# Ending a fused attention and expert kernel without GpSimd's drain

## The chip, the cores and the metric

The kernel runs on one core of one Trainium2 chip. The metric is the device time of one execution in microseconds (us); the time of a kernel is the median of several runs.

## The reference

`setup_inputs()` gives q, k, v (4 batches, 8 heads, 768 positions, 64 wide), 8 memory keys and values, and two sets of weights. Cut to what is computed:

```python
x = attention(q, k, v, mem_k, mem_v)      # chunks of 32 queries, 16 keys before, 8 behind, 8 memory keys
h = x @ w_in                              # x: 3072 tokens x 512, w_in: 512 x 1024
s = h * softmax(h)
x = (layer_norm(s) * g_ln) @ w_out        # 3072 x 512
logits = x @ w_gate                       # 8 experts
e = argmax(logits)
gate = softmax(logits)[e] * sigmoid(x @ w_output_gate)[e]
out = gate * (relu(x @ w1[e]) @ w2[e])    # each token by its own expert alone
```

All of it is float32.

## The kernel before

The program is one block with an instruction stream for each of the five engines, written by hand and tied together by named semaphores.

The first stage runs over 24 blocks of 128 tokens (attention, the first expert layer, the logits of the routing) and stores each block's rows of x and logits in a DRAM tensor (`x2_dram`, x_rows in the trace). Then the tokens are sorted by expert, and the second stage runs over tiles of 128 tokens that all belong to one expert. The number of tiles depends on the data and is held in a register: `last_tile` loads the number of the last one, and `walk_c` runs the tiles in a loop and calls `ending` with the last tile, once for an even and once for an odd one, of which one branch runs.

For each tile GpSimd's stream does three things. `gather` (DMA at L631) fetches the tile's 128 rows from DRAM by an indirect DMA into one of two buffers `xs`. `quads_x` (L643) copies these rows within the chip's memory by four DMAs into `x_quads`, from which VectorE transposes them; each of the four adds 16 to the semaphore `x_quads_s`. The first four tiles (`ROWS_BY_PE = 4`) go without `quads_x`. `scatter` (L653) writes a tile's 128 result rows `ys_even` or `ys_odd` to the output by an indirect DMA, which adds 16 to `sca_s[0]` or `sca_s[1]` when it has landed. A step of the walk issues the gather and the copies for the tile three ahead and the scatter for the tile two behind, and gathers go on past the last tile; the last two scatters are issued by `ending`.

SyncE's stream ends by waiting for all scatters by their semaphores (L549, L550). GpSimd's stream ends with `ending`. Then the block closes.
Of the kernel before, what the change touches and what calls it, by code (L numbers as in the profile page):

```python
# [58 lines left out]
QUADS = P // 32  # L59
BY_PE = 3  # L60
ROWS_BY_PE = 4
# [26 lines left out]
def at_least(eng, sem, value):  # L88

    if isinstance(value, int) and value <= 0:  # L90
        return
    eng.wait_ge(sem, value)

def build(nc, q_in, k_in, v_in, w_in, wout_t_in, g_in, gates_in, experts_in, const_in, const_bf_in, x2_dram, out):
    with ExitStack() as ctx:  # L96
        def sem(name):
            return ctx.enter_context(nc.semaphore(name))
# [255 lines left out]
        x_quads_s = sem("x_quads_placed")  # L354
# [15 lines left out]
        out_ps_s = sem("expert_out_done")  # L370
        ys_s = [sem(f"result_ready{n}") for n in range(2)]

        block = ctx.enter_context(nc.Block())

        def walk_a(eng, step):

# [17 lines left out]
        def last_tile(eng):  # L394

            eng.wait_ge(tbl_s, 2)
            return eng.value_load(expert_tbl[0:1, 2, 0:1], min_val=E - 1 - LEAST, max_val=NTILE - 1 - LEAST)
# [156 lines left out]
        def _(pool):  # L554
# [91 lines left out]
            def scatter(t):  # L646

                at_least(pool, sca_s[t.par], t.half * 16)
                nc.gpsimd.tensor_copy(rows_out[:, t.par:t.par + 1], row_tbl[:, bass.ds(t.i, 1)]).then_inc(row_out_s, 1)
                pool.wait_ge(row_out_s, t.i + 1)  # L650
                pool.wait_ge(ys_s[t.par], t.half + 1)
                pool.sem_inc(issued_s, 1)
                nc.gpsimd.indirect_dma_start(  # L653
                    out=out, out_offset=bass.IndirectOffsetOnAxis(ap=rows_out[:, t.par:t.par + 1].bitcast(U32), axis=0),
                    in_=ys[t.par][:, :], in_offset=None,
                    bounds_check=NTOK - 1, oob_is_err=False).then_inc(sca_s[t.par], 16)
# [23 lines left out]
            def ending(t):  # L680
                scatter(t + -1)
                scatter(t)

            last = last_tile(pool)
            gather(At(0, 3))
            gather(At(0, 4))
            quads_x(At(0, 4))
            scatter(At(0, 0))
            walk_c(pool, last, step, ending)

# [1094 lines left out]
```

## Time and profile before

| | us |
|---|---|
| median of 3 runs | 707.28 |
| lowest and highest of them | 706.56, 708.86 |
| span of the profiled execution | 711.2 |
| the profiled execution's own time | not given apart from its span |

The span reaches from the first to the last instruction of the program. The execution that was profiled is another one than the three timed runs.
### The profile page before, as it was taken

The numbers are of one execution on the slowest core, as the hardware profiler recorded it, in microseconds if no ns is written. First come the engines' busy times: TensorE is split into PE (matmuls) and PEld (weight loads), VectorE is DVE, ScalarE is ACT, GpSimd is POOL, SyncE is SP. The second block draws the span as 40 slices with busy tenths as digits, with TensorE's granted clock in tenths as the row PEclk, the third lists the DMA queues.
The fourth block names the chain that finished last, engine by engine and source line by source line (L and its number), as shares of the span: only waits on it lengthen the run. The fifth ranks groups of instructions, "written<-read, shape, count | busy, mean of one in ns | idle before, by whom it ended". The sixth has DMA issues, their size and how long they took to land.

```text
span 711.2 us, 16483 instructions
## 1 busy us (share of the span) xinstructions
PE 676.8 (95%) x5070; PEld 580.4 (82%) x5071; DVE 497.9 (70%) x804; ACT 350.4 (49%) x783; POOL 239.2 (34%) x490
## 2 busy tenths in 40 slices
PE   7798989999999999999999889999999999899985
PEld 6677889898999989989987677888888888688863
DVE  5777798888888888887736638546677757595342
ACT  3554656656656656655424435224463636262220
POOL 3112434554411211211302434544444444353451
PEclk9899999999999999999999999999999999999997
DMA  9906997788676676642254779856979897835430
GB/s 317 326 25 141 224 249 183 198 213 211 161 196 147 159 196 149 151 135 66 66 181 120 216 212 247 220 109 172 275 183 285 211 259 215 227 101 117 107 84 32
DMA packets 69366, 125.97 MB, mean 177 GB/s; under 512 B 10574, under 2 KB 43598, under 8 KB 69200
## 3 DMA queue, kind: packets, MB, share of 16 engines
q1 hardware_dynamic: 43872, 84.62, 43.8%
q0 software_dynamic: 9616, 24.33, 11.4%
q10 hardware_dynamic: 15840, 16.52, 10.8%
q8 instruction: 22, 0.36, 0.2%
q14 instruction: 16, 0.13, 0.1%
HBM read 74.05 MB, written 14.09 MB: 124 GB/s over the span
## 4 chain that ended last, share of the span: by engine, by line
PE 78%; DVE 6%; DMA 5%; issue 4%; ACT 3%; ACTq 2%; POOL 1%; SPq 1%; DVEq 0%; POOLq 0%
PE banks L1427 70%; PE banks L1463 3%; DMA x_quads<-xs 2%; PE banks L1445 2%; ACT prob L721 1%; ACTq L832 1%; DMA q_sb<-q_t 1%; DVE hmax L1052 1%; DMA xs<-x_rows,rows_now 1%; DVE banks L1040 1%; DVE uT_lo L1035 1%; PE banks L1578 1%; DMA u_quads<-u_sb 1%; DMA prob_quads<-prob 0%; ACT rT_hi L843 0%
## 5 line engine op out<-in xcount | busy, mean ns | idle before, releaser
L1427 PE MATMUL banks<-slots_hi_lo,rT_hi 128*128 128x512 f32 x464 | 144.9, 394 | 2.5 <-DVE rT_lo L1239 2.4
L1427 PE MATMUL banks<-slots_hi_lo,xsT_hi 128*128 128x512 f32 x464 | 127.3, 397 | 7.6 <-issue 4.9
L1427 PEld LDWEIGHTS banks<-slots_hi_lo,xsT_hi 128*128 128x128 f32 x464 | 88.0, 191 | 28.3 <-issue 10.2
L1427 PEld LDWEIGHTS banks<-slots_hi_lo,rT_hi 128*128 128x128 f32 x464 | 87.5, 190 | 21.7 <-issue 3.2
L1427 PE MATMUL banks<-slots_hi_lo,rT_lo 128*128 128x512 f32 x232 | 91.0, 392 | 0.0
L1427 PE MATMUL banks<-wout_hi,uT_hi 128*128 128x264 f32 x384 | 81.4, 293 | 2.5 <-DVE probT L1031 1.3
L643 POOL DMA_DIRECT2D x_quads<-xs x112 | 63.5, 572 | 48.0 <-DMA xs<-x_rows,rows_now 38.1
L1427 PE MATMUL banks<-wout_hi,uT_lo 128*128 128x264 f32 x384 | 78.0, 285 | 0.0
L1427 PE MATMUL banks<-wout_lo,uT_hi 128*128 128x264 f32 x384 | 78.0, 285 | 0.0
L1427 PE MATMUL banks<-slots_hi_lo,xsT_lo 128*128 128x512 f32 x232 | 72.7, 395 | 0.0
L1239 DVE TENSOR_TENSOR rT_lo<-banks,rT_hi 128x1024 fp32r<-128x1024 f32 x29 | 35.5, 1225 | 49.0 <-ACT rT_hi L843 46.8
L1427 PEld LDWEIGHTS banks<-wout_hi,uT_hi 128*128 128x128 f32 x384 | 60.7, 189 | 7.4 <-DVE probT L1031 1.6
L1427 PE MATMUL banks<-win_hi,xT_hi 128*128 128x512 f32 x192 | 61.2, 401 | 3.3 <-DVE xT_lo L1083 1.8
L1373 DVE TENSOR_TENSOR slots_hi_lo<-raw_w,slots_hi_lo 128x1024 fp32r<-128x1024 f32 x56 | 64.3, 1207 | 0.0
L825 ACT ACTIVATE r_sb<-banks 128x1024 f32<-128x1024 f32 x26 | 26.7, 1027 | 75.3 <-PE banks L1427 53.8
L721 ACT ACTIVATE prob<-banks,smax 128x96 f32<-128x96 f32 x168 | 54.5, 350 | 16.2 <-DVE smax L1014 15.1
L575 POOL TENSOR_TENSOR rwork<-sqsum,roots 128x1 f32<-128x1 f32 x24 | 4.6, 190 | 171.0 <-ACT e_sb L762 168.4
L1427 PE MATMUL banks<-win_lo,xT_hi 128*128 128x512 f32 x192 | 60.1, 395 | 0.0
L1427 PE MATMUL banks<-win_hi,xT_lo 128*128 128x512 f32 x192 | 60.1, 395 | 0.0
L1427 PEld LDWEIGHTS banks<-wout_lo,uT_hi 128*128 128x128 f32 x384 | 59.6, 188 | 0.0
L1427 PEld LDWEIGHTS banks<-wout_hi,uT_lo 128*128 128x128 f32 x384 | 59.3, 189 | 0.0
L769 ACT ACTIVATE uT_hi<-banks 128x1024 fp32r<-128x1024 f32 x24 | 24.7, 1028 | 67.2 <-DVE banks L1040 66.2
(183 smaller groups left out, 1236.5 us busy)
## 6 DMA issues: line engine op xcount, KB each, us to landing
raw_w<-experts SPq DMA_DIRECT2D x56, 512.0 KB, 5.3
r_quads<-r_sb ACTq DMA_DIRECT2D x104, 128.0 KB
u_quads<-u_sb SPq DMA_DIRECT2D x88, 128.0 KB, 3.4
v_sb<-v_win SPq DMA_DIRECT2D x24, 384.0 KB, 4.9
k_sb<-k_win SPq DMA_DIRECT2D x22, 384.0 KB, 3.8
prob_quads<-prob SPq DMA_DIRECT2D x63, 128.0 KB, 3.8
x_quads<-xs POOLq DMA_DIRECT2D x112, 64.0 KB
x_rows<-x SPq DMA_DIRECT2D x24, 264.0 KB, 2.1
```

The lines of the kernel that those rows point to most:

```text
L643: pool.dma_start(x_quads[a * 32:(a + 1) * 32, :], xs[t.par][:, a * (DM // QUADS):(a + 1) * (DM // QUADS)]).then_inc(x_quads_s, 16)
L721: last = nc.scalar.activation(by_stripe[:, :, u, :], score_ps[:, u * P:u * P + KEYS].rearrange("p (b j) -> p b j", b=STRIPES), ACT.Exp, sc ...
L769: nc.scalar.activation(uT_hi[b.par][:, :], turn_ps, ACT.Copy).then_inc(uhi_s, 1)
L825: nc.scalar.activation(r_sb[:, :], h_ps, ACT.Relu).then_inc(relu_s, 1)
L832: act.dma_start(r_quads[t.par][a * 32:(a + 1) * 32, :], r_sb[:, a * (DF // QUADS):(a + 1) * (DF // QUADS)]).then_inc(r_quads_s, 16)
L1035: nc.vector.tensor_tensor(uT_lo[b.par][:, :], turn_ps, uT_hi[b.par][:, :].bitcast(F32), ALU.subtract).then_inc(ulo_s, 1)
L1040: return nc.vector.transpose(turn_ps.rearrange("p (c j b) -> p b c j", c=KF, b=QUADS), quads[:, :].rearrange("p (b c i) -> p b c i", b=QUA ...
L1239: nc.vector.tensor_tensor(rT_lo[t.par][:, :], turn_ps, rT_hi[t.par][:, :].bitcast(F32), ALU.subtract).then_inc(rtlo_s, 1)
L1373: nc.vector.tensor_tensor(slot[:, EW + hi:EW + hi + CH], raw[part][:, c * CH:(c + 1) * CH], slot[:, hi:hi + CH].bitcast(F32), ALU.subtract ...
L1427: ins = mm(o, lhs, rhs(part, k, n), start=(k == first and lhs is not None and part == 0 and parts == (0, 1)), stop=(k == final and parts = ...
L1445: last = mm(ps[c * UNIT:(c + 1) * UNIT, u * P:u * P + KEYS], q_sb[b.par][rows, a, c * UNIT:(c + 1) * UNIT], k_sb[b.par][rows, a, c, :], st ...
L1463: last = mm(attn_ps[half * D:(half + 1) * D, a * P + c * UNIT:a * P + (c + 1) * UNIT], v_sb[b.par][0:KEYS, c, a * P + half * D:a * P + (ha ...
```

## The change

The block is opened with `no_gpsimd_drain=True`, so that it closes without a DRAIN on GpSimd; the other engines keep theirs. In `ending`, GpSimd gets a wait behind the last scatter, for the count that `x_quads_s` has when all copies of `quads_x` have landed.

```diff
-        block = ctx.enter_context(nc.Block())
+        block = ctx.enter_context(nc.Block(no_gpsimd_drain=True))
...
             def ending(t):
                 scatter(t + -1)
                 scatter(t)
+                pool.wait_ge(x_quads_s, (t + (4 - ROWS_BY_PE)).i * QUADS * 16)
```

`QUADS` is 4, and `(t + 0).i` is the number of the last tile.

## Rows read from the trace of the kernel before

**Rows 1.** The page: span, busy time by engine, chain that ended last.

```profile
span 711.2 us, 16483 instructions
...
PE 676.8 (95%) x5070; PEld 580.4 (82%) x5071; DVE 497.9 (70%) x804; ACT 350.4 (49%) x783; POOL 239.2 (34%) x490
...
PE 78%; DVE 6%; DMA 5%; issue 4%; ACT 3%; ACTq 2%; POOL 1%; SPq 1%; DVEq 0%; POOLq 0%
```

**Rows 2.** Chain of waits from 702 us on: start us, length us, what.

```profile
701.89 0.69 PE banks L1427 x3
...
702.70 0.76 DVE ys_even L1381
...
704.29 1.09 POOLq L96
```

**Rows 3.** Busy time by stretch: bounds, us and instructions by engine, clock, DMA.

```profile
core 0: us, PE busy (x) PEld busy (x) DVE busy (x) ACT busy (x) POOL busy (x), PEclk, DMA share, GB/s
...
705.40:707.00 1.60, 0.00 (x0) 0.00 (x0) 0.00 (x0) 0.00 (x0) 0.00 (x0) 0.50 0.23 87
707.00:711.20 4.20, 0.00 (x0) 0.00 (x0) 0.00 (x0) 0.00 (x0) 0.00 (x0) 0.50 0.00 0
```

**Rows 4.** Instructions of line L96: ns shortest/median/longest, first and last start us.

```profile
L96 POOLq EVENT_SEMAPHORE  x2: 17/17/17, 711.0 to 711.1; - x2
L96 ACTq DRAIN  x1: 891/891/891, 694.7 to 694.7; - x1
L96 PEldq DRAIN  x1: 3908/3908/3908, 698.7 to 698.7; - x1
L96 DVEq DRAIN  x1: 574/574/574, 702.9 to 702.9; - x1
L96 POOLq DRAIN  x1: 6646/6646/6646, 704.3 to 704.3; - x1
L96 SPq DRAIN  x1: 7/7/7, 707.3 to 707.3; - x1
L96 SPq EVENT_SEMAPHORE  x1: 17/17/17, 711.1 to 711.1; - x1
```

**Rows 5.** GpSimd's timeline at the end: start us, length us, operation, idle before.

```profile
691.42 2.27 POOL L643 DMA_DIRECT2D x_quads<-xs  x4
...
704.36 1.03 POOL L653 DMA_INDIRECT out<-ys_even,rows_out  x1 [4.55 <-DVE ys_even L1381]
```

**Rows 6.** Line L653 from 700 us on: its DMA's time to landing.

```profile
DMA to landing us min/median/max: 2.6/2.6/2.6
```

**Rows 7.** Instructions of line L550, SyncE's waits for the scatters.

```profile
L550 SPq EVENT_SEMAPHORE  x2: 17/17/17, 707.0 to 707.2; - x2
```

**Rows 8.** Instructions of line L1777, the barrier at the kernel's start.

```profile
L1777 POOLq EVENT_SEMAPHORE  x2: 17/17/17, 0.7 to 0.7; - x2
...
L1777 POOLq DRAIN  x1: 168/168/168, 0.5 to 0.5; - x1
L1777 POOL MEMSET const-uint8-127<- x1: 100/100/100, 0.5 to 0.5; 128x1 uint8 x1
L1777 SPq EVENT_SEMAPHORE  x1: 17/17/17, 0.8 to 0.8; - x1
```

**Rows 9.** DMAs that GpSimd issues: count, KB each, median us to landing.

```profile
x_quads<-xs POOLq DMA_DIRECT2D x112, 64.0 KB
...
stage<-experts POOLq DMA_DIRECT2D x8, 512.0 KB, 5.5
...
xs<-x_rows,rows_now POOLq DMA_INDIRECT x32, 3.5
out<-ys_even,rows_out POOLq DMA_INDIRECT x15, 2.8
out<-ys_odd,rows_out POOLq DMA_INDIRECT x14, 3.2
```

**Rows 10.** DMA from 693.2 to 699 us: busy tenths in 40 slices; queues.

```profile
DMA  9203900930000000002000000000000000000000
...
q14 instruction: 1, 0.01, 0.5%
```

**Rows 11.** Register and branch instructions of GpSimd at lines L404 and L409.

```profile
L404 POOLq COMPARE_BRANCH  x5: 45/45/50, 692.6 to 694.0; - x5
L404 POOLq ALU_OP  x3: 32/32/35, 692.6 to 694.0; - x3
...
L409 POOLq FUSED_REGOPS  x2: 44/47/50, 693.0 to 693.7; - x2
```

## The prediction

> **What bounds the kernel now.** I read the page first. The span is 711.2 us; TensorE is busy for 95% of it and carries 78% of the chain that ended last [rows 1]. So nearly all the time is matmul work that no line of the diff touches. The diff touches the last microseconds alone, and from here on I read only those.
>
> The chain of waits shows how the kernel ends: the last matmuls, the last result written by VectorE at 702.70, then GpSimd's handing out of the last scatter, put down to the block's end, from 704.29 for 1.09 us, to about 705.4 [rows 2]. Behind that piece the chain has no more, though the span runs 5.8 us further. Those 5.8 us are what there is to explain.
>
> The table by stretch shows what is busy in them. From 705.4 to 707.0 only the DMA engines are (23%); from 707.0 to 711.2 nothing is: all five engines are at 0.00 and the DMA share is 0.00 [rows 3]. The last 4.2 us are therefore neither arithmetic nor transfer.
>
> The instructions of the block's end (all at one line, L96) show what they are [rows 4]. Every engine has a DRAIN there. ScalarE's begins at 694.7, TensorE's at 698.7 and lasts 3.9 us, VectorE's begins at 702.9 and lasts 0.57, SyncE's begins at 707.3 and lasts 7 ns. GpSimd's begins at 704.3 and lasts 6646 ns: it ends at 710.95. After it come GpSimd's two EVENT_SEMAPHOREs at 711.0 and 711.1 and one on each other engine at 711.1, and the span ends. So four engines have reported by 707.3, and all wait for GpSimd to 710.95.
>
> Is GpSimd's DRAIN waiting for something that must come? The last scatter begins at 704.36 and leaves GpSimd at 705.39 [rows 5]; it lands 2.6 us after its start, at 707.0 [rows 6]. SyncE waits for the same landing and passes both its waits at 707.0 and 707.2 [rows 7]. Of the 6.65 us of DRAIN, 2.7 us (704.3 to 707.0) cover the scatter; the other 3.95 us run with all the data in place and nothing moving.
>
> **What the change removes.** It removes that DRAIN from GpSimd's end. The end of the block then is set by the next one late, which is SyncE: it waits for every scatter by name and reports at 707.3. The steps after a report are read off GpSimd's own: 710.95 to the end of the span at 711.2 is 0.25 us. The barrier at the kernel's start bears this out: GpSimd's DRAIN begins at 0.5, lasts 168 ns, its semaphores are at 0.7 and the others' at 0.8 [rows 8]. New end: 707.3 + 0.25 = 707.55. Saved: 711.2 − 707.55 = 3.65 us.
>
> What else could then be late? TensorE's DRAIN ends at 698.7 + 3.9 = 702.6, VectorE's at 703.5, ScalarE's at 695.6 [rows 4]: all before SyncE. GpSimd's sequencer does not stand still while its engine hands out a scatter: the DRAIN was begun at 704.3, the scatter at 704.36 [rows 4, 5]. A semaphore instruction put there can do the same.
>
> **What the change adds.** One wait on GpSimd behind the last scatter, for all x_quads transfers. Its value is the number of the last tile times 64; tiles are counted by two kinds of scatter, 15 and 14, so the last is 28 and the value 1792, which is 112 transfers at 16 [rows 9]. The last four of them are handed out from 691.42 to 693.69 [rows 5]. Their packets end some 1.3 us into the stretch from 693.2 (nine slices of 0.145 us), about 694.5, and no packet but one of instructions follows in it [rows 10]. The semaphore stands at its value some 10 us before GpSimd asks for it, so the wait ends at once. Its price is that of working out the value: two or three register instructions at 32 to 50 ns [rows 11] and 17 ns of semaphore, 0.1 to 0.2 us. They come after 704.2, so they end by 704.4 and lie under the 2.9 us until SyncE reports. Nothing stands behind them on GpSimd's queue but the barrier. If that cover were gone they would cost 0.2 us, one twentieth of the saving. Below nothing is excluded too: a wait that was met long before brings nothing forward.
>
> No DMA is moved, added or taken away, and nothing before 704.2 changes on any queue.
>
> **The one unknown.** Everything hangs on whether the 3.95 us of DRAIN that follow the landing are paid in a timed run, and vanish. The profiled span, 711.2, is 3.9 us above the median of 707.28 and 2.3 above the highest run (708.86); the profile does not show what lies around its span. So one profiled run alone can't say that the timed runs have this tail at full length. I bound it by rows of the same engine. Low end: GpSimd's DRAIN at the kernel's start, 168 ns, which ends with the MEMSETs ahead of it [rows 8]; with such a tail the end would be set by SyncE already, and the change would be worth 0. High end: the row itself, 3.65 us. The two DRAINs differ in what went before: none of GpSimd's DMAs stands ahead of the first, and 112 + 8 + 32 + 15 + 14 = 181 ahead of the last [rows 9]. That makes 22 ns for each if the tail is bookkeeping over them, which is an estimate from these rows and would not depend on being profiled. I take the high end, as the row is of this very instruction at this very place.
>
> The Trainium skill speaks against it. PSUM — Partial Sum Buffer (Engine vs sequencer instructions) says that a drain waits for its engine to go fully idle; read alone, this lets the DRAIN end with the scatter's landing, SyncE's report at 707.3 would be the bound before and after, and the sum would be 0 instead of 3.65. The trace disagrees on the tail: the instruction stays 3.95 us after the last landing [rows 3, 4, 6].
>
> Sum: 707.28 − 3.65 = 703.6 us, 0.52% faster. About 0.3%, 2.1 us here, is what a measurement of this kernel can tell from no change.
>
> **The rivals.**
>
> *The job is put off, not dropped, or the tail is the profile's.* What GpSimd does in those 3.95 us may have to be done before the next run can start; whatever runs behind the block would then do it after 707.55, and a time that counts what lies around the span stays where it is. A tail that only a profiled run has gives the same result. For it: the engine was at work on something of its own, not on a transfer, and the profile exceeds the median by just about the tail. Against it: the trace holds no record behind the span, and the 181 DMAs stand ahead of the DRAIN in a timed run as in a profiled one. Time: 707.3, with 706.2 to 708.4 as its own range. In the changed kernel the profiled span would still fall to 707.5. Beside it: VectorE: DVE Perf Modes (The DRAIN you can't avoid) tells of DRAINs that the runtime itself puts on all five engines ahead of and behind a kernel; one behind this kernel could take over the job. No run here shows one.
>
> *The job costs more later.* If GpSimd takes it up only behind the barrier and pays the whole DRAIN there, 6.65 us, instead of the 3.95 that follow the landing, the end comes at 707.55 + 6.65 = 714.2, 3.0 us later than now: 710.3 us, 0.4% slower. It decides from 3.65 + 2.1 = 5.8 us of work behind the barrier. Against it: of the 6.65 us, 2.7 were waiting for a scatter that will have landed by then.
>
> *Another wait takes its place.* Were the wait's value one that is reached only late, GpSimd would still be last. The count of 1792 and the packets' end at 694.5 exclude it, short of a register value gone wrong, which would not end at all. I give it no share of its own.
>
> **How the numbers follow.** Forecast, 3.65 us saved: 0.62, own range 702.6 to 704.7 (1 us either way, as the runs before lie 0.7 and 1.6 us around their median). Put off or the profile's own: 0.31. Costs more later: 0.07. The first is faster by over 0.3%, the second within it, the third slower. The predicted time is 703.6. The range has to reach the second case to leave out no more than 2 in 10: 702.6 to 707.9.
>
> **What would show it.** In the profile after: no DRAIN of GpSimd at the block's end; its first EVENT_SEMAPHORE right behind SyncE's report, within 0.1 us; no stretch over 0.5 us after the last landing in which nothing is busy; a span of 707.5 if all before is as in this trace, or in any case an end 0.55 us behind the last scatter's landing where it now is 4.2 behind. The scatter's start, now 0.9 us after VectorE's last result ends (702.70 + 0.76 to 704.36), should stay [rows 2, 5]. The prediction is wrong if the span shrinks by 3.6 and the time does not (the job was put off), if another engine's DRAIN reports after SyncE, or if a DRAIN of GpSimd is still there.

## The result

The changed kernel is faster: ratio to the kernel before 0.994, 95% interval 0.9924 to 0.9957, from 14 runs of each (medians 705.49 and 708.92 us). That is 3.0 to 5.4 us; the forecast was 3.65. A repetition on another occasion gave 0.9956 (0.9936 to 0.9976). The 14 runs of before have a higher median than the three that stood ahead of the prediction, so the absolute 703.6 came out low by 1.9 us. The difference came out near the forecast: 3.4 us between the two medians, 4.3 by the ratio.

The instructions of the block's end after (columns as in [rows 4]):

```profile
L96 SPq EVENT_SEMAPHORE  x2: 17/17/17, 700.5 to 700.6; - x2
L96 POOLq EVENT_SEMAPHORE  x2: 17/17/17, 700.5 to 700.6; - x2
L96 ACTq DRAIN  x1: 901/901/901, 687.8 to 687.8; - x1
L96 PEldq DRAIN  x1: 3913/3913/3913, 691.8 to 691.8; - x1
L96 DVEq DRAIN  x1: 591/591/591, 696.0 to 696.0; - x1
L96 SPq DRAIN  x1: 7/7/7, 700.4 to 700.4; - x1
```

GpSimd has no DRAIN any more. SyncE's, at 700.4, is the last, and GpSimd's first semaphore instruction follows at 700.5, where before it stood 3.7 us behind SyncE's report [rows 4]. Three more rows give the rest of the end: VectorE's last result in the chain of waits, GpSimd's timeline with the last scatter, and that scatter's time to landing.

```profile
695.82 0.76 DVE ys_even L1382
...
697.47 1.03 POOL L653 DMA_INDIRECT out<-ys_even,rows_out  x1 [4.56 <-DVE ys_even L1382]
...
DMA to landing us min/median/max: 2.6/2.6/2.6
```

The scatter starts 0.9 us behind the end of VectorE's result (696.58), as before. It lands at 697.47 + 2.6 = 700.1, and the span ends at 700.7: 0.6 us later, where before it was 4.2 [rows 3, 6]. The stretch in which nothing is busy has shrunk from 4.20 us [rows 3] to this:

```profile
700.10:700.70 0.60, 0.00 (x0) 0.00 (x0) 0.00 (x0) 0.00 (x0) 0.00 (x0) 0.50 0.00 0
```

**The spans differ by more than the end.** 711.2 − 700.7 = 10.5 us, but the end gives 3.6 of them. The rest lies ahead of the last scatter (704.4 and 697.5), and a table by stretch shows what it is. Before:

```profile
0.00:26.00 26.00, 19.70 (x251) 17.24 (x253) 16.64 (x21) 10.83 (x14) 9.39 (x14) 0.87 0.95 331
26.00:351.10 325.10, 315.93 (x3164) 283.10 (x3163) 270.29 (x429) 195.57 (x530) 86.53 (x236) 1.00 0.64 165
351.10:600.00 248.90, 243.58 (x1248) 200.82 (x1247) 153.65 (x266) 111.39 (x183) 99.51 (x169) 0.99 0.76 204
600.00:704.40 104.40, 97.58 (x413) 79.26 (x411) 57.30 (x89) 32.59 (x58) 42.79 (x73) 0.97 0.46 123
```

After, with bounds at the same places in the program (26 us, the first gather, some 0.5 us behind the start of the 19th scatter, the last scatter):

```profile
0.00:26.00 26.00, 20.60 (x266) 18.37 (x267) 16.36 (x21) 10.84 (x14) 9.43 (x14) 1.00 0.95 334
26.00:349.40 323.40, 313.39 (x3150) 280.80 (x3149) 271.24 (x429) 195.77 (x530) 86.29 (x235) 1.00 0.65 165
349.40:596.00 246.60, 242.17 (x1250) 199.87 (x1250) 153.61 (x266) 111.38 (x183) 99.98 (x169) 1.00 0.75 206
596.00:697.50 101.50, 95.55 (x411) 77.66 (x409) 57.29 (x89) 32.49 (x58) 42.67 (x73) 0.98 0.49 126
```

The last column but two is TensorE's granted clock. Length times what is missing to 1.00 gives 26 × 0.13 + 248.9 × 0.01 + 104.4 × 0.03 = 9.0 us before and 101.5 × 0.02 = 2.0 us after: 7.0 us, against 6.9 found. Part by part the sum fits less well. Up to the first gather the clock would cost before 3.4 us and before is 1.7 us behind; in the next stretch it is 2.5 against 2.3, in the last 1.1 against 2.9. That the totals agree to 0.1 us is partly luck. Narrower stretches of before show where the clock was low:

```profile
16.00:24.00 8.00, 5.69 (x43) 4.65 (x44) 5.30 (x7) 6.37 (x9) 4.16 (x3) 0.65 1.06 358
408.00:413.00 5.00, 2.92 (x9) 2.30 (x10) 1.67 (x3) 0.49 (x3) 2.49 (x5) 0.80 1.06 326
606.00:611.00 5.00, 2.47 (x7) 1.67 (x7) 3.92 (x5) 1.48 (x4) 1.02 (x3) 0.79 1.07 240
```

By the starts of its gathers, before is 1.7 us behind after at 386 us, 4.2 at 423, 3.5 to 5.3 from there to 611, and 6.9 from 633 on, so the lag grows around these stretches. So the profiled execution of before had more time at the lower of TensorE's two levels (1.2 and 2.4 GHz), and by these rows that part of the 10.5 is a difference between two executions and not the change's. Single runs of one kernel lie up to 9 us apart here. The clock has a part in that, too: in one set of 23 runs the longest took 712.98 us at a mean granted clock of 0.983 and the shortest 705.77 us at 0.993. So only ratios over many runs are read below.

### The profile page after: what moved, and what is told of

Read it like the earlier page. It is cut to its first block, busy times and chain, and to the rows that moved or that the text cites. A ratio compares the mean times of both kernels' runs of the same rounds, so it can differ in the third digit from the quotient of the medians.

```text
span 700.7 us, 16487 instructions
## 1 busy us (share of the span) xinstructions
PE 671.7 (96%) x5070; PEld 576.7 (82%) x5071; DVE 498.5 (71%) x804; ACT 350.5 (50%) x783; POOL 239.4 (34%) x490
## 4 chain that ended last, share of the span: by engine, by line
PE 79%; DVE 7%; DMA 4%; issue 4%; ACT 3%; ACTq 1%; SPq 1%; POOL 0%; DVEq 0%; POOLq 0%
PE banks L1428 71%; PE banks L1464 3%; PE banks L1446 2%; DMA r_quads<-r_sb 1%; ACT prob L722 1%; DMA q_sb<-q_t 1%; DMA x_quads<-xs 1%; DVE hmax L1053 1%; ACTq L833 1%; DVE banks L1041 1%; DVE uT_lo L1036 1%; PE banks L1579 1%; DMA u_quads<-u_sb 1%; DMA prob_quads<-prob 0%; ACT rT_hi L844 0%
## 5 line engine op out<-in xcount | busy, mean ns | idle before, releaser
L1428 PE MATMUL banks<-slots_hi_lo,xsT_hi 128*128 128x512 f32 x464 | 124.9, 391 | 5.8 <-issue 3.9
L1428 PEld LDWEIGHTS banks<-slots_hi_lo,xsT_hi 128*128 128x128 f32 x464 | 86.4, 188 | 25.9 <-issue 8.4
```

Of the source, the lines that this page charges most:

```text
L1428: ins = mm(o, lhs, rhs(part, k, n), start=(k == first and lhs is not None and part == 0 and parts == (0, 1)), stop=(k == final and parts = ...
```

## The experiments

**The wait alone, the drain alone.** First the two halves of the diff, each by itself.

```diff
 e1_wait_alone
-        block = ctx.enter_context(nc.Block())
+        block = ctx.enter_context(nc.Block())              # drain kept
+                pool.wait_ge(x_quads_s, (t + (4 - ROWS_BY_PE)).i * QUADS * 16)
 e2_drain_alone
+        block = ctx.enter_context(nc.Block(no_gpsimd_drain=True))    # and no added wait
```

> The added wait alone, with GpSimd's drain kept. If the gain is the drain's tail, nothing moves: time within 0.3% of before, GpSimd's DRAIN at the end about 6.6 us long and ending 3.9 us after the last scatter's landing. If the wait, or the way it shifts the code, has a part in the gain, the time falls or rises by over 0.3%.

Measured: 1.0017 (0.9997 to 1.0036), no difference that can be told. The end is that of before:

```profile
L96 POOLq DRAIN  x1: 6562/6562/6562, 702.5 to 702.5; - x1
L96 SPq DRAIN  x1: 7/7/7, 705.4 to 705.4; - x1
```

> The drain left out without the added wait. If the gain is the drain's tail, the time is that of the change: 0.5% below before (3.65 us), with the end of the span about 0.55 us behind the last scatter's landing. If the wait matters, it differs from the change by over 0.3%.

Measured: 0.9947 (0.9926 to 0.9968). The wait costs and brings nothing that can be told; the drain alone gives the gain of the change.

**A drain between the last two scatters.** If the time after the landing is bookkeeping, it can be done earlier; if it is the price of a drain, it can't.

```diff
 e3_drain_before_last
             def ending(t):
                 scatter(t + -1)
+                nc.gpsimd.drain()
                 scatter(t)
```

> The block's drain kept, and a second drain put on GpSimd between the last two scatters, where GpSimd waits for VectorE's result anyway. If the tail is bookkeeping over the DMAs issued since the last drain (22 ns each, 181 of them before, 1 here), the last DRAIN ends within 0.3 us of the landing, the second one takes the 4 us beside TensorE's work, and the time is within 0.3% of the changed kernel (0.5% below before). If the tail is a fixed price of a drain behind a scatter, the last DRAIN still ends 3.9 us after the landing and the time is that of before or longer.

Measured: 0.9969 (0.9949 to 0.9988), half of the gain. The rows are the added drain (L682), the block's (L96), SyncE's waits, and GpSimd's timeline:

```profile
L682 POOLq DRAIN  x1: 6734/6734/6734, 693.9 to 693.9; - x1
...
L96 POOLq DRAIN  x1: 2785/2785/2785, 702.0 to 702.0; - x1
...
L550 SPq EVENT_SEMAPHORE  x2: 17/17/17, 704.7 to 704.9; - x2
...
700.89 0.18 POOL L649 COPY rows_out<-row_tbl 128x1 int32 x1 [5.73 <-issue]
702.07 1.03 POOL L653 DMA_INDIRECT out<-ys_even,rows_out  x1 [1.00 <-POOL rows_out L649]
```

The last DRAIN, with a single DMA since the one before, ends at 702.0 + 2.785 = 704.8; the scatter landed at 704.7. The tail of 3.95 us is gone, so it is not a fixed price of draining behind a scatter. The added DRAIN, with 180 DMAs ahead of it, took the long time in its place, until 700.6, and this was too late: VectorE's last result was ready at 699.1 (its instruction ran from 698.34 for 0.75), and 0.9 us of preparation after that, as before, would have put the scatter at 700.0. It began at 702.07, 2.1 us late. That is about the missing half, and it is a mistake in my expectation, which gave the added DRAIN 4 us and not 6.7.

**More DMAs.** The estimate of 22 ns for each of all 181 can be tested by number.

```diff
 e4_more_dmas
-                pool.dma_start(stage, experts_in[0, :, bass.ds(c * CH, CH)]).then_inc(pool_in, 16)
-                pool.wait_ge(pool_in, c * 16 + 16)
+                for n in range(8):
+                    pool.dma_start(stage[:, n * P:(n + 1) * P], experts_in[0, :, bass.ds(c * CH + n * P, P)]).then_inc(pool_in, 16)
+                pool.wait_ge(pool_in, c * 128 + 128)
 e8_copies_halved
-                for a in range(QUADS):
+                for a in range(2 * QUADS):
...
+                                   xs[t.par][a % 2 * 64:a % 2 * 64 + 64, ...]).then_inc(x_quads_s, 16)
```

> GpSimd's eight loads of expert 0 in the first stage are cut into eight pieces each, so that 237 of its DMAs stand ahead of the last DRAIN instead of 181. By bookkeeping at 22 ns each the DRAIN ends 5.2 us after the last landing; by a fixed price 3.9 us after it; if only the most recent DMAs count, 3.9 us too.

> Each of the four copies of a tile's gathered rows cut into two of half the rows, so that a step issues ten of GpSimd's DMAs instead of six, with the same bytes; 293 stand ahead of the last DRAIN. If the walk goes over at most some 68 DMAs whatever their size, the DRAIN still takes 5.5 us after the last hand-out. If the list is bounded by the rows or bytes in it, it holds up to ten sixths as many DMAs and the DRAIN takes up to 9 us.

In each pair of rows the DRAIN and the last hand-out, first with 237 DMAs in all (e4):

```profile
L96 POOLq DRAIN  x1: 6646/6646/6646, 702.1 to 702.1; - x1
...
702.20 1.03 POOL L654 DMA_INDIRECT out<-ys_even,rows_out  x1 [4.75 <-DVE ys_even L1382]
```

then with 293, ten in each step in place of six (e8):

```profile
L96 POOLq DRAIN  x1: 6139/6139/6139, 709.9 to 709.9; - x1
...
709.95 1.01 POOL L654 DMA_INDIRECT out<-ys_even,rows_out  x1 [4.74 <-DVE ys_even L1382]
```

From the end of the hand-out to the end of the DRAIN it is 708.75 − 703.23 = 5.5 us with 237, 716.04 − 710.96 = 5.1 with 293, and 710.95 − 705.39 = 5.6 before, with 181 [rows 4, 5]. More DMAs, early or late, smaller or not, don't lengthen it: the DRAIN of e4 ends 3.9 us behind SyncE's wait for the last landing (704.9), where 22 ns for each had 5.2. The estimate of 22 ns over all of them is wrong, and a list that is bounded by rows or bytes, which had up to 9 us for e8, does not fit either. Why e8's is 0.5 us shorter is open. Each of the two kernels was timed once (710.78 us, and 718.03 with more to hand out in each step).

**Drains at measured distances.**

```diff
 e5_drains_spaced
             def step(t):
+                if not isinstance(t.i, int) and t.off == 0:
+                    for n in (8, 12, 18, 26):
+                        with pool.If(t.i == n):
+                            nc.gpsimd.drain()
                 gather(t + 3)
 e6_drain_each_step
             def step(t):
+                nc.gpsimd.drain()
                 gather(t + 3)
```

> The block's drain kept, and a drain put ahead of the steps of tiles 8, 12, 18 and 26, so that 53, 24, 36 and 48 of GpSimd's DMAs lie between one DRAIN and the one before, and 20 ahead of the last. Measured from the end of the last hand-out before it, the DRAIN took 5.55 us in all kernels with 181 or 237 DMAs ahead of it, and 5.47 with one DMA fewer on its list. Theory L, a walk over the DMAs still listed at 0.08 us each, up to some 68: 4.3, 2.0, 3.0, 3.9 and 1.6 us, none shorter than the landing of what was handed out last (1.5 to 3 us). Theory K, a fixed price of 5.5 us once more than one DMA stands on the list: 5.5 us at all five. Theory M, 22 ns for each DMA since the last drain: 1.2, 0.5, 0.8, 1.1 and 0.4, so that only the landings show.

The four added DRAINs, in order, and the block's; then what was busy in the four stretches that they cover:

```profile
L676 POOLq DRAIN  x1: 5707/5707/5707, 461.5 to 461.5; - x1
...
L676 POOLq DRAIN  x1: 8138/8138/8138, 504.9 to 504.9; - x1
...
L676 POOLq DRAIN  x1: 7565/7565/7565, 573.9 to 573.9; - x1
...
L676 POOLq DRAIN  x1: 3973/3973/3973, 660.1 to 660.1; - x1
...
L96 POOLq DRAIN  x1: 3568/3568/3568, 702.7 to 702.7; - x1
```

```profile
461.50:467.20 5.70, 5.70 (x27) 4.73 (x26) 3.43 (x7) 1.40 (x4) 0.00 (x0) 1.00 0.42 70
504.90:513.00 8.10, 8.10 (x36) 6.51 (x36) 4.26 (x9) 1.93 (x5) 0.10 (x1) 1.00 0.94 225
573.90:581.50 7.60, 7.60 (x36) 6.28 (x35) 4.21 (x8) 2.15 (x5) 0.00 (x0) 1.00 1.04 270
660.10:664.10 4.00, 4.00 (x19) 3.30 (x19) 1.77 (x3) 1.28 (x4) 0.00 (x0) 1.00 0.72 149
```

The second and third fell where the DMA engines were full (shares 0.94 and 1.04). The length of these four is not all work, as each began right behind the hand-out of four copies. Cut where the last packet of those copies ended, the first and the fourth look like this; behind them come the only queue that moves anything in the fourth's second part, which is not q0, GpSimd's, and SyncE's waits at the end:

```profile
464.40:467.20 2.80, 2.80 (x14) 2.33 (x13) 1.83 (x6) 0.00 (x0) 0.00 (x0) 1.00 0.00 0
...
660.90:664.10 3.20, 3.20 (x16) 2.66 (x15) 0.97 (x1) 1.28 (x4) 0.00 (x0) 1.00 0.81 154
...
q10 hardware_dynamic: 546, 0.49, 80.8%
...
L550 SPq EVENT_SEMAPHORE  x2: 17/17/17, 705.5 to 705.7; - x2
```

So with 53 DMAs since the last DRAIN 2.8 us of the 5.7 follow the last packet, and with 48 it is 3.2 of 4.0. These are upper bounds of the work behind the landing, as a landing comes some time after the last packet (0.7 us in e6, at 418.3 after 417.6). With 20 the landing itself is on record: 705.4 (scatter at 702.82, 2.6 us), and the DRAIN ends at 706.3, 0.9 us behind it.

So it is no fixed price (K). Nor is it 22 ns each, hidden by the landings (M), or 0.08 us each beside them (L): by both the DRAIN with 20 would have ended with the landing. It grows with the number of DMAs since the last drain, and here the work follows the landing. The time since the last drain is not what counts: the 53 were spread over 461 us, the 48 over 79, and the parts behind the packets are alike.

> The block's drain kept, and a drain at the head of every step of GpSimd's second stage, so that six DMAs lie between two of them and eight ahead of the last. By L or M every DRAIN ends with the landing of the last copies (within 0.2 us), the last one too, and the span ends 0.6 us after the last landing. By K each takes 5.5 us, and GpSimd, which has 4 to 5 us free in a step, falls behind: the time rises by 10 us or more.

```profile
L673 POOLq DRAIN  x27: 1976/2556/8098, 400.0 to 724.0; - x27
...
L96 POOLq DRAIN  x1: 3089/3089/3089, 743.5 to 743.5; - x1
L96 SPq DRAIN  x1: 7/7/7, 746.5 to 746.5; - x1
```

With six DMAs each, the median DRAIN is 2.6 us, where K wanted 5.5. How much of that is work shows where the landing is on record. The rows are one such DRAIN, the last copy ahead of it and its time to landing, and SyncE's waits at the end:

```profile
L673 POOLq DRAIN  x1: 3345/3345/3345, 415.3 to 415.3; - x1
...
L643 POOL DMA_DIRECT2D x_quads<-xs x1: 548/548/548, 415.6 to 415.6; - x1
...
DMA to landing us min/median/max: 2.7/2.7/2.7
...
L550 SPq EVENT_SEMAPHORE  x2: 17/17/17, 746.2 to 746.5; - x2
```

The copy lands at 418.3 and the DRAIN ends at 418.6, 0.3 us behind it, with six DMAs on its list. The last one, with eight, ends at 746.6, 0.4 us behind its landing at 746.2, beside SyncE's report. L and M had 0.2 us at most. With 1 or 2, 6, 8 and 20 DMAs the work behind the landing is thus 0.1, 0.3, 0.4 and 0.9 us: by these rows some 0.04 us for each DMA, an estimate.

The one run took 748.51 us, 39 us more than before: a drain at the head of each step makes GpSimd wait for the copies of that step to land ahead of the next gather. A part of the 39 us may be TensorE's clock, whose mean was 0.972 in this run and 0.99 in most runs of before. I had tied such a loss to K alone; a cheap drain in a loop is dear by what it waits for.

**The drain ahead of both last scatters.** Here nothing is left out, the work is only put where GpSimd has time.

```diff
 e7_drain_first_of_ending
             def ending(t):
+                nc.gpsimd.drain()
                 scatter(t + -1)
                 scatter(t)
```

> The block's drain kept, and a drain put ahead of the last two scatters, where GpSimd has 3.6 and then 4.5 us of waiting. By L or M it takes the bookkeeping off the end: the last but one scatter is handed out about 1 us later, the last one when it was before, the last DRAIN ends within 0.3 us of the landing, and the time is that of the change (0.5% below before), though nothing is left out. By K the last DRAIN keeps its 5.5 us and the time is that of before.

Measured: 0.9922 (0.9901 to 0.9942). The rows are the added DRAIN, the block's end, SyncE's waits and GpSimd's timeline:

```profile
L681 POOLq DRAIN  x1: 5381/5381/5381, 691.7 to 691.7; - x1
...
L96 POOLq DRAIN  x1: 2834/2834/2834, 701.6 to 701.6; - x1
...
L550 SPq EVENT_SEMAPHORE  x2: 17/17/17, 704.3 to 704.5; - x2
...
698.99 1.03 POOL L653 DMA_INDIRECT out<-ys_odd,rows_out  x1 [0.98 <-POOL rows_out L649]
...
701.65 1.03 POOL L653 DMA_INDIRECT out<-ys_even,rows_out  x1 [1.43 <-DVE ys_even L1382]
```

The added DRAIN takes 5.4 us until 697.1, with 179 DMAs ahead of it, its last hand-out over since 691.0 and no packet of GpSimd's queue after 691.9. The last scatter still starts when VectorE's result releases it (701.65); only the one before comes later, at 698.99, some 3 us and not 1, which delays nothing that follows. The block's DRAIN ends at 704.4, with the landing at 704.3.

**Both once more, on one chip.** The ratio of this kernel lay below that of the change, so I ran the two together.

> The changed kernel once more, beside the next one on the same chip. If the gain is the end's alone: 0.5% below before (ratio 0.995, 3.65 us), and time less span the same 1.7 us as for before.

> The kernel with both drains, the first ahead of the last two scatters, once more. If hiding the drain's work is worth as much as leaving it out, its ratio is that of the changed kernel within 0.2%. If the earlier drain gives something of its own (a shorter list for the later hand-outs), it stays below the changed kernel by 0.2% or more, as the first pair of figures (0.9922 to 0.994) would have it.

Measured: 0.9956 (0.9936 to 0.9976) for the change, 0.9962 (0.9938 to 0.9986) with the drain kept and moved. They can't be told apart; the drain ahead of the end gives nothing of its own.

**What lies around the span.** Each timed run lists its span beside its time. Time less span is 1.7 us on average in the 23 runs of before that went with the last pair (1.63 to 1.82), 1.7 in the 12 of the change (1.65 to 1.77) and 1.7 in the 12 with the drain moved. What left the span did not come back in the rest of the time.

## Why the prediction was right

**The end and its price.** The step "new end: 707.3 + 0.25" held: SyncE's DRAIN at 700.4, the span's end at 700.7. Landing to end was forecast at 0.55 us and is 0.6, and GpSimd's first semaphore instruction follows SyncE's report within 0.1 us. Of the signs that were named, one failed by a little: the stretch with nothing busy lasts 0.6 us and not at most 0.5, a bound that the forecast of 0.55 did not keep either. The saving of 3.65 us is 0.51% of 708.92, inside the intervals of the change (0.43% to 0.76% in the first comparison, 0.24% to 0.64% in the second) and of the drain alone.

**The added wait.** Forecast at 0.1 to 0.2 us under cover; alone it moves nothing that can be told, as e1 shows. It adds one register instruction of 41 ns at L683, and its semaphore condition stands on the branch that follows (L413), which has the length that it had before (43 ns).

**The rival that the job is put off.** It had 0.31. It predicted that the span falls and the time does not; both fell alike, with 1.7 us around the span in either kernel. That the profile exceeded the median by just about the tail (3.9 us), which spoke for this rival, was chance: with 1.7 us around it, the profiled execution took some 712.9 us, an estimate, which is 5.6 above the median and 4.0 above that of the 14 runs. It was an execution at a low clock (0.983), as the run of 712.98 us was. Whatever may run between two launches outside of the timed stretch is not shown by any run here.

**The rival that the job costs more later.** The time would have risen by 3.0 us; it fell.

**The rule that a drain waits for its engine to go idle.** The Trainium skill (PSUM — Partial Sum Buffer, Engine vs sequencer instructions) says that a drain waits until its engine is fully idle. Read as "until its last landing", the rule gives a lower bound only: in e3 and e7, with one and two DMAs ahead of the block's DRAIN, it ends 0.1 us behind the landing, with 20 it is 0.9 us, and before it is 3.95.

**What was wrong in it.** The estimate of 22 ns for each of all 181 DMAs, which I used to believe the tail. The number that counts is not all of them: 181, 237 and 293 give 5.6, 5.5 and 5.1 us behind the hand-out. Below that it does count: up to 20 DMAs since the last drain the tail behind the landing grows by some 0.04 us each, twice the estimate, and 48 and 53 give at most 3.2 and 2.8 us. So the tail is work over DMAs since the last drain, and it stops growing before 180. And the split into 2.7 us of waiting and 3.95 of work is not how it runs with a long list: with no hand-out going on and next to nothing left to land, the work took 5.4 us by itself (e7). In e3 the added DRAIN ended 5.5 us behind the hand-out (695.2 to 700.6), about as before (5.6), though that scatter landed 3.7 us after its start and not 2.6. So before the work ran beside the landing, too. None of this enters the sum, which rests on the row of the DRAIN itself. Why the work stops growing is open: older entries may leave the list on their own, but no run here looks into the list.

## What to carry to other kernels

Look at the last microseconds behind the last landing: when one engine's closing instruction lasts on with every engine and queue at zero, the time by which it outlasts the others is pure loss, and removing it, or running the same instruction once where that engine waits anyway, is worth that time and no more. Other engines must then already wait by name for every transfer that the drain covered. Place such a drain with its full length in mind: one scatter later, it took back half of the gain, and one in each step of a loop cost 39 us.

## What the runs showed of the hardware that was not expected

- GpSimd's DRAIN behind a long series of its DMAs ends 5.4 to 5.6 us after its start or after the last hand-out, whichever is later, the same for 179, 181 and 237 of them (5.1 with 293). With few DMAs since the last drain its work follows the last landing: 0.1 us for 1 or 2, 0.3 for 6, 0.4 for 8, 0.9 for 20.
- Two executions of nearly the same program differ by 6.9 us ahead of the last scatter, and the lag grows around stretches in which one of them had TensorE at the lower clock (0.65, 0.80 and 0.79 on average); the profiled span of a single execution is no measure of a change of 0.5%.
- Without GpSimd's DRAIN each of the other engines has an EVENT_SEMAPHORE of its own behind its DRAIN, where before the DRAIN itself reported; SyncE's report comes about 0.1 us behind its DRAIN by that (700.4 and 700.5).
